# Theta of a batch's last 64 tokens from one stationary tile that holds rounded part and remainder

**Trace summary.** How to read it: one execution, slowest core, us unless ns; L and a number is a source line. 1 busy time by engine, 2 the same in 40 slices (tenths; PEclk the granted TensorE clock), 3 DMA queues, 4 the chain that set the end, 5 groups by cost and what they waited for, 6 DMA issues and landing times.

```text
span 525.7 us, 10133 instructions
## 1 busy us (share of the span) xinstructions
PE 507.4 (97%) x4279; PEld 460.0 (88%) x4281; DVE 271.1 (52%) x507; ACT 228.4 (43%) x401; POOL 97.6 (19%) x67
## 2 busy tenths in 40 slices
PE   7879899999999999999999999999999999999996
PEld 3668789889989989889999899898998989989995
DVE  5988368565755515576226726156261462806260
ACT  3788625567544745473016552314223036224221
POOL 1677813028200550304005000000000000000000
PEclk9999999999999999999999999999999999999999
DMA  8995334004400100202004000200002000020002
GB/s 271 323 272 146 117 123 143 1 19 150 134 2 1 46 24 1 80 2 81 1 1 153 24 1 0 81 2 0 1 1 99 2 2 0 1 82 0 1 8 93
DMA packets 14285, 32.73 MB, mean 62 GB/s; under 512 B 1696, under 2 KB 2080, under 8 KB 14240
## 3 DMA queue, kind: packets, MB, share of 16 engines
q1 hardware_dynamic: 13952, 31.79, 19.7%
q10 hardware_dynamic: 288, 0.30, 0.2%
HBM read 27.36 MB, written 4.72 MB: 61 GB/s over the span
## 4 chain that ended last, share of the span: by engine, by line
PE 89%; DVE 4%; DMA 2%; POOL 2%; ACT 1%; issue 1%; DVEq 0%
PE psum L916 27%; PE psum L918 26%; PE psum L917 26%; PE psum L908 2%; PE psum L895 2%; PE psum L882 2%; DMA vv<-v_dram 2%; PE psum L1002 2%; PE psum L946 1%; DVE probs L681 1%; DVE rowmax L677 1%; PE psum L875 1%; DMA near<-near_dram 1%; POOL z_lo L456 1%; POOL probs L445 1%
## 5 line engine op out<-in xcount | busy, mean ns | idle before, releaser
L916 PE MATMUL psum<-w_tok_hi,z_hi 128*128 128x288 f32 x288 | 87.3, 303 | 2.3 <-POOL z_lo L456 1.1
L917 PE MATMUL psum<-w_tok_lo,z_hi 128*128 128x288 f32 x288 | 84.8, 294 | 0.0
L918 PE MATMUL psum<-w_tok_hi,z_lo 128*128 128x288 f32 x288 | 84.8, 294 | 0.0
L916 PEld LDWEIGHTS psum<-w_tok_hi,z_hi 128*128 128x128 f32 x288 | 54.0, 188 | 3.9 <-issue 1.4
L917 PEld LDWEIGHTS psum<-w_tok_lo,z_hi 128*128 128x128 f32 x288 | 54.1, 188 | 0.0
L918 PEld LDWEIGHTS psum<-w_tok_hi,z_lo 128*128 128x128 f32 x288 | 54.0, 188 | 0.0
L456 POOL TENSOR_TENSOR z_lo<-trig,z_hi 128x1152 fp32r<-128x1152 f32 (+2 forms) x13 | 32.2, 2478 | 60.0 <-ACT z_hi L534 59.9
L743 DVE TENSOR_TENSOR xT<-psum,xT 128x288 f32<-128x288 f32 x32 | 14.5, 456 | 53.5 <-PE psum L918 53.5
L916 PE MATMUL psum<-u_hi,w_ch_hi 128*128 128x288 f32 x128 | 37.8, 295 | 1.2 <-DVE u_lo L754 1.2
L916 PE MATMUL psum<-w_sp_hi,vn_hi 128*128 128x288 f32 x128 | 38.5, 301 | 0.0
L917 PE MATMUL psum<-w_sp_lo,vn_hi 128*128 128x288 f32 x128 | 37.7, 295 | 0.0
(11 more groups left out here) (147 smaller groups left out, 1220.9 us busy)
## 6 DMA issues: line engine op xcount, KB each, us to landing
qk<-qk_dram SPq DMA_DIRECT2D x24, 416.0 KB, 4.8
vv<-v_dram SPq DMA_DIRECT2D x24, 288.0 KB, 4.3
stage<-w_dram SPq DMA_DIRECT2D x20, 256.0 KB, 3.0
out_dram<-result SPq DMA_DIRECT2D x16, 256.0 KB, 2.0
stage<-w_dram SPq DMA_DIRECT2D x14, 288.0 KB, 6.3
out_dram<-result SPq DMA_DIRECT2D x4, 128.0 KB, 2.3
bias<-w_dram SPq DMA_DIRECT2D x1, 288.0 KB, 2.7
near<-near_dram ACTq DMA_DIRECT2D x1, 224.0 KB, 4.1
```

The source lines that it names most:

```text
L916: nc.tensor.matmul(out, sh, mh, start=(first and i == 0), stop=False)
L917: nc.tensor.matmul(out, sh, ml, start=False, stop=False)
L918: last = nc.tensor.matmul(out, sl, mh, start=False, stop=(final and i == len(steps) - 1))
```

**Timings so far.**

- device time, median of 3 runs: 527.79 us (527.23 to 531.8)
- span of the profiled execution: 525.7 us
- TensorE matmul busy: 507.4 us, 97%
- TensorE weight load busy: 460.0 us, 88%
- VectorE busy: 271.1 us, 52%
- ScalarE busy: 228.4 us, 43%
- GpSimd busy: 97.6 us, 19%
- TensorE's granted clock: 9 tenths or more in all 40 slices

**Task.**

```python
B, H, S, D = 4, 8, 576, 64      # window 32; heads 4 to 7 dilated by 4
scores = q @ k.T / sqrt(D), masked causally to the window
attn_out = softmax(scores) @ v   # to x: (B, S, 512)

theta = x @ w_theta                        # 512 x 512
zr, zi = x * cos(theta), x * sin(theta)
y = einsum('ts,bsd->btd', w_tok_r, zr) + einsum('ts,bsd->btd', w_tok_i, zi)
u = x + y
x = u + maximum(u @ w_ch, 0.0)

h = maximum(x @ w_in, 0.0)                 # 512 x 1024
u, v = h[..., :512], h[..., 512:]
v_n = (v - mean(v)) / sqrt(var(v) + 1e-6)
v_s = einsum('ts,bsd->btd', w_spatial, v_n) + b_spatial
out = (u * v_s) @ w_out
```

**Modification.** For the tail the stationary tile tail_parts holds the rounded part of the 64 tokens in its first 64 columns and the remainder in its last 64. It is multiplied with w_theta's rounded part and with its remainder, two products for each of four feature tiles, 8 in all. The bank then holds in its upper half of partitions what the rounded x gives, and in its lower half what the remainder gives (with lo x lo as well). ScalarE copies the lower half into the upper half of turns (lower_half), and VectorE adds it to the upper half in PSUM before the angle is taken. Angle, cosine and sine of the tail then run on 64 partitions; the sine reads the upper half and writes the lower one. The rounding and the remainder of x cover 64 columns for each feature tile in place of 128. xtail remains for the transposition of x.

```diff
@@ -133,7 +133,7 @@
              ("rowmax", [P, 2, NJ], f32), ("den", [P, 2, NJ], f32), ("rden", [P, 2, NJ], f32)],
             pair("w_ch", KD, DM) + pair("u", KD, S) + [("vtail_hi", [P, 2, FF], f32r)])
         m |= region(
-            pair("xs", XS, KD, P) + [("xtail", [P, KD, P], f32)]
+            pair("xs", XS, KD, P) + [("xtail", [P, KD, P], f32), ("tail_parts", [P, KD, P], f32r)]
             + [("turns", [P, XS, DM], f32),
                ("trig", [P, NZ, DM], f32)],
             [("hT", [P, KD, S], f32)] + pair("o", KD, S) + [("v", [P, VS, FF], f32), ("result", [P, 2, DM], f32)]
@@ -150,7 +150,7 @@
         stage, bias = m["stage"], m["bias"]
         qk, vv, near, mask, probs, probsT = (m[n] for n in ("qk", "vv", "near", "mask", "probs", "probsT"))
         rowmax, den, rden = (m[n] for n in ("rowmax", "den", "rden"))
-        xtail, turns, trig = (m[n] for n in ("xtail", "turns", "trig"))
+        xtail, tail_parts, turns, trig = (m[n] for n in ("xtail", "tail_parts", "turns", "trig"))
         hT, v, result = m["hT"], m["v"], m["result"]
 
         def parts(name):
@@ -186,6 +186,7 @@
             sem(n) for n in ("scored", "max_ready", "centered_ready", "exp_ready", "sum_ready", "den_ready", "rden_ready",
                              "probs_ready", "probs_turned", "probsT_ready"))
         values_mixed, xT_ready = sem("values_mixed"), sem("xT_ready")
+        lower_ready, summed = sem("lower_ready"), sem("summed")
         xtail_ready, xs_hi_ready, xs_lo_ready, theta_done, x_turned = (
             sem(n) for n in ("xtail_ready", "xs_hi_ready", "xs_lo_ready", "theta_done", "x_turned"))
         whole_ready, turns_ready, abs_ready, trig_ready, z_ready, z_hi_ready, z_lo_ready = (
@@ -504,14 +505,20 @@
             def x_hi(b, s):
                 n = b * NS + s
                 act.wait_ge(xT_ready, x_here(b, s))
+                if s == FULL:
+                    if b:
+                        act.wait_ge(theta_done, b * NS)
+                    nc.scalar.copy(tail_parts[:, :, 0:TAIL], xT[:, :, b, FULL * P:S]).then_inc(xs_hi_ready, 1)
+                    return
                 if n >= XS:
                     act.wait_ge(theta_done, n - XS + 1)
-                if s == FULL:
-                    act.wait_ge(xtail_ready, b + 1)
-                    src = xtail[:, :, :]
-                else:
-                    src = xT[:, :, b, s * P:(s + 1) * P]
-                nc.scalar.copy(xs[0][:, n % XS], src).then_inc(xs_hi_ready, 1)
+                nc.scalar.copy(xs[0][:, n % XS], xT[:, :, b, s * P:(s + 1) * P]).then_inc(xs_hi_ready, 1)
+
+            def lower_half(b):
+
+                n = b * NS + FULL
+                act.wait_ge(theta_done, n + 1)
+                nc.scalar.copy(turns[0:TAIL, n % XS, :], bank(("theta", n))[TAIL:P, :]).then_inc(lower_ready, 1)
 
             def sines(n):
                 b, s = divmod(n, NS)
@@ -520,9 +527,10 @@
                     act.wait_ge(z_lo_ready, splits(b - 1, KD - 1))
 
                 cos_rows, sin_rows = (slice(0, P), slice(0, P)) if s < FULL else (slice(0, TAIL), slice(TAIL, P))
+                here = slice(0, rows(s))
                 cos_at, sin_at = (s, FULL + s) if s < FULL else (2 * FULL, 2 * FULL)
                 nc.scalar.activation(trig[cos_rows, cos_at, :], turns[cos_rows, n % XS, :], ACT.Abs).then_inc(abs_ready, 1)
-                nc.scalar.activation(trig[sin_rows, sin_at, :], turns[sin_rows, n % XS, :], ACT.Sin, scale=TWO_PI)
+                nc.scalar.activation(trig[sin_rows, sin_at, :], turns[here, n % XS, :], ACT.Sin, scale=TWO_PI)
                 act.wait_ge(abs_ready, n + 1)
                 nc.scalar.activation(trig[cos_rows, cos_at, :], trig[cos_rows, cos_at, :], ACT.Sin, scale=-TWO_PI,
                                      bias=half_pi[cos_rows, :]).then_inc(trig_ready, 1)
@@ -646,6 +654,8 @@
                         x_tail(b)
                     if s + XS < NS:
                         x_hi(b, s + XS)
+                    if s == FULL:
+                        lower_half(b)
                     sines(b * NS + s)
                 if what == "table":
                     nc.scalar.activation(warm[:, :], half_pi[:, :], ACT.Sin)
@@ -708,14 +718,19 @@
 
             def angle(n):
 
-                theta = bank(("theta", n))[:, :]
+                b, s = divmod(n, NS)
+                theta, here = bank(("theta", n))[0:rows(s), :], turns[0:rows(s), n % XS, :]
                 dve.wait_ge(theta_done, n + 1)
                 if n >= XS:
                     dve.wait_ge(trig_ready, n - XS + 1)
-                whole = turns[:, n % XS, :].bitcast(i32)
+                if s == FULL:
+                    dve.wait_ge(lower_ready, b + 1)
+                    nc.vector.tensor_tensor(theta, theta, here, ALU.add).then_inc(summed, 1)
+                    dve.wait_ge(summed, b + 1)
+                whole = here.bitcast(i32)
                 nc.vector.tensor_scalar(whole, theta, TURN, None, ALU.mult).then_inc(whole_ready, 1)
                 dve.wait_ge(whole_ready, n + 1)
-                nc.vector.scalar_tensor_tensor(out=turns[:, n % XS, :], in0=theta, scalar=TURN, in1=whole,
+                nc.vector.scalar_tensor_tensor(out=here, in0=theta, scalar=TURN, in1=whole,
                                                op0=ALU.mult, op1=ALU.subtract).then_inc(turns_ready, 1)
 
             def rotate(n):
@@ -727,9 +742,12 @@
 
             def x_lo(n):
                 b, s = divmod(n, NS)
-                src = xT[:, :, b, s * P:(s + 1) * P] if s < FULL else xtail[:, :, :]
+                if s < FULL:
+                    src, hi, lo = xT[:, :, b, s * P:(s + 1) * P], xs[0][:, n % XS], xs[1][:, n % XS]
+                else:
+                    src, hi, lo = xT[:, :, b, FULL * P:S], tail_parts[:, :, 0:TAIL], tail_parts[:, :, TAIL:P]
                 dve.wait_ge(xs_hi_ready, n + 1)
-                nc.vector.tensor_tensor(xs[1][:, n % XS], src, xs[0][:, n % XS].bitcast(f32), ALU.subtract).then_inc(xs_lo_ready, 1)
+                nc.vector.tensor_tensor(lo, src, hi.bitcast(f32), ALU.subtract).then_inc(xs_lo_ready, 1)
 
             def z_lo(b, j):
                 dve.wait_ge(z_hi_ready, split_at(b, j) + 1)
@@ -935,6 +953,14 @@
                 n = b * NS + s
                 out = free(("theta", n))
                 pe.wait_ge(xs_lo_ready, n + 1)
+                if s == FULL:
+
+                    for k in range(KD):
+                        for i in range(2):
+                            last = nc.tensor.matmul(out[:, :], tail_parts[:, k, :], W["theta"][i][:, k, :],
+                                                    start=(k == 0 and i == 0), stop=(k == KD - 1 and i == 1))
+                    last.then_inc(theta_done, 1)
+                    return
                 product(out[:, :], [(both(xs, every, n % XS, k, every), both(W["theta"], every, k, every))
                                     for k in range(KD)]).then_inc(theta_done, 1)
```

**Estimate beforehand.** TensorE was taken as nearly saturated where theta is made, so the wait ending last at each of four tails counts: +1.5 + 1.3 - 0.9 - 0.5 = +1.4 us on 527.79, forecast 529.2 us, between 526.5 and 530.8.

**Outcome.** The edit cost 0.69% of the run time.

The changed kernel took 531.70 us (median of 8 runs, 529.97 to 533.96) against 527.35 us for the kernel before; the ratio is 1.0069, 95% interval 1.005 to 1.0088. (The ratios of this document are those recorded with each measurement; they are not the quotient of the two medians, which here would be 1.0082.) The median is 4.35 us higher where 1.4 us more was forecast, and it lies above the range. Two repeats beside other kernels gave 1.0052 (1.0028 to 1.0076) and 1.0073 (1.005 to 1.0096). The profiled span is 529.8 us against 525.7 us.

The account below looks back on a forecast made before the run.

Parts of the forecast that it names:

- The chain in batch 0: Batch 0's tail: ScalarE busy until 54.77 us, then copy and addition; the chain, and with it TensorE, about 1.5 us later.
- The chain in batch 1: Last mixing block waits for the tail's bank; copy and addition put the angle at 112.2 instead of 110.9, losing 1.3 us.
- The gain in batches 2 and 3: Bank wanted only after a further mixing block, so the longer chain is covered; batch 2 gains 0.9, batch 3 about 0.5 us.
- The strongest way to the other side: Waits in batches 0 and 1 absorbed by later slack or earlier ScalarE start; 3.7 us of products come off, giving 524.5 us.

**Why the prediction was wrong.**

The forecast was 529.2 us in a range of 526.5 to 530.8; 531.70 us was measured, 4.35 us above the kernel before where 1.4 us was forecast. In the traces the change makes 4.1 us of span, and the account below is of these.

**The main cause of the slowdown: in batches 0 and 1 the joining of the halves stands on the path.** The product's two halves of partitions are joined by a copy on ScalarE (0.58 us) and an addition on VectorE (0.69 us), and when theta was done ScalarE was still busy for some 1.3 us in batch 0 and 0.95 us in batch 1. Net of the four products saved this moved the angle (VectorE's first pass over theta) 1.5 us later in each, and TensorE with it: its wait for the turns in batch 1 grew from 0.6 to 2.9 us. Both waits then lowered TensorE's clock as well, which is the next point. With copy and addition left out (theta then lacks what x's remainder gives) the kernel took 524.11 us, 7.6 us less than the changed kernel, ratio 0.9912 (0.9892 to 0.9932); with the change in batches 0 and 1 alone 533.42 us, 1.0091 (1.0065 to 1.0117).

**The step that failed: each wait was counted as long as it is, and TensorE taken to go on at full speed behind it.** The sum had no term for the clock. Both waits made TensorE idle for 2.9 us at a stretch, and behind each the granted clock was 0.50 (1.2 GHz) for some 3.4 us; a mixing block took 5.21 us instead of 3.71. By the starts in the traces this is 0.67 us in batch 0 and 1.50 in batch 1, 2.2 us of the 4.1 us. With products that nobody reads put into both waits, and nothing else changed, the clock stayed at 1.00, the block took 3.70 us, the span was 527.6 us in place of 529.8, and the kernel took 529.84 us where the changed kernel beside it took 532.09 us. Those two intervals overlap a little (1.0004 to 1.0058 and 1.005 to 1.0096), so it is the traces that carry the point. Without this term the account is about as forecast: 1.5 + 1.5 - 0.9 - 0.5 = 1.6 us, to which a wait of 0.35 us comes that is told below.

**The chain in batch 0, forecast +1.5 us: right**, the angle began at 56.16 instead of 54.63 us. That TensorE would wait there for GpSimd's remainder z_lo was not so: its two waits for z_lo (1.1 us) shrank to one of 0.2 us, and the long one was for ScalarE's copy of the attention probabilities, which comes behind the tail's sines. As one stretch of 2.9 us it turned the delay into a loss of clock as well.

**The chain in batch 1, forecast +1.3 us: nearly right**, 1.48 us were measured. From the end of ScalarE's sines to the start of the angle it took 1.46 us, where the sum had 1.32 for the copy and the addition without their hand-overs.

**The gain in batches 2 and 3, forecast 0.9 and 0.5 us: right**, 0.93 us, and 0.91 less 0.43 us for a longer wait for u_lo, the remainder of u. With the change in these two batches alone the kernel took 526.70 us, ratio 0.9975 (0.9955 to 0.9995).

**Not in the sum: 0.35 us** of a wait at 296 us for a remainder that ScalarE and VectorE make behind a GpSimd pass. It is in all three traces of the changed kernel (0.2 to 0.4 us) and not in the one of the kernel before, but also in the trace with copy and addition left out (0.5 us), so joining the halves is not its cause. Its cause stays open.

**The strongest way to the other side**, the waits absorbed by later slack and 524.5 us, did not come about: the 5.15 us that TensorE was behind after batch 1 were still there at the tail of batch 2, less the 0.93 us of its four products. Its number lies near that of the kernel without copy and addition (524.11 us), but by another way: there the long waits do not arise (0.7 us for the turns in batch 1).

The four products can be made to pay. With the whole turns taken from the upper half first and the lower half added last, read by VectorE from PSUM without a copy, the kernel took 525.84 us, ratio 0.9967 (0.9939 to 0.9995), and with one mixing block moved behind the tail of batch 1 as well 525.24 us, ratio 0.9948 (0.9925 to 0.997). That is 0.9 us of products saved at each tail for 0.7 us of chain.

**What to carry to other kernels.**

Work taken from a saturated engine counts only where no other chain ends last; a hand-over through two other engines (here 1.4 us, after 0.95 to 1.3 us in which the first of them was still busy) is to be priced at every place it occurs, by what wants the result and when. When a wait of TensorE grows from below one microsecond to about three, read the granted clock behind it and allow for what the following products may lose at 1.2 GHz (here 2.2 us, more than the whole slowdown of 1.4 us that had been forecast). Let the correction term come last, so that the first passes need not wait for it, and read it where it already lies.

**What the runs showed of the hardware.**

A VectorE pass of 64x512 with both operands in SBUF took 2.17 and 2.28 us where it began within a GpSimd pass of 2.4 us, and 0.68 us otherwise; with one operand in PSUM it took 0.69 us beside the same GpSimd pass. VectorE took one operand from partitions 64 to 127 of PSUM and the other from partitions 0 to 63 of SBUF in one pass, in 0.69 us, which made a ScalarE copy across partitions unnecessary.

From 40 us of the span on, the fourteen traces hold eleven waits of TensorE of 2.5 to 3.1 us; ten were followed by a fall to half clock, and one of 2.5 us (halves added last from a copy, batch 0) was not.

The fall was not always the same: at the wait of 2.9 us in batch 1 the half clock lasted some 3.4 us in one trace of the changed kernel and some 6.8 us in another, the end of the wait included, where the mixing block took 6.4 us (114.01 to 120.44) instead of 5.21.

Waits of 0.3 and 0.8 us in the kernel before and single ones of 1.4 and 1.6 us in the later kernels were not followed by a fall there. Short waits were no safe sign, though: two of 0.7 and 0.6 us at 200 us were followed by a fall in one trace of the changed kernel (0.57 from 202 to 206 us) and not in the two others, and between 30 and 40 us a wait of 1.4 us was in one kernel (0.50 from 34 to 36 us) and not in the changed kernel's first trace.
